# Retention attention taken in steps of 128 rows, with the scores of a step in two column halves and the turning products gathered once per pair of heads

**Profiler page.** One profiled execution on the slowest core, in us unless ns is written; L12 is line 12 of the kernel. 1 busy time (PEld: TensorE's weight loads), 2 busy tenths in 40 slices (PEclk: granted clock), 3 DMA queues, 4 the chain that ended last, 5 costly groups with the idle time before them and its releaser, 6 DMA issues.

```text
span 680.6 us, 13476 instructions
## 1 busy us (share of the span) xinstructions
PE 666.0 (98%) x4361; PEld 556.4 (82%) x4362; DVE 283.4 (42%) x603; ACT 213.1 (31%) x500; POOL 367.3 (54%) x227
## 2 busy tenths in 40 slices
PE   7999999999999999999999999999999999999997
PEld 6767777687888888888888888888998998998996
DVE  4666666682232332331432232345364076056041
ACT  2555555502222222222122122233533334244212
POOL 3655556147459999999999996988030010000000
PEclk9999999979999999999999999999999999999999
DMA  9998887206934334444344442351121002100102
GB/s 278 327 291 251 262 250 220 54 17 205 322 140 154 128 123 149 139 152 137 124 141 138 139 154 77 98 157 44 37 68 57 16 19 75 47 1 6 58 1 79
DMA packets 59065, 87.43 MB, mean 128 GB/s; under 512 B 5440, under 2 KB 32352, under 8 KB 58912
## 3 DMA queue, kind: packets, MB, share of 16 engines
q1 hardware_dynamic: 40736, 63.69, 30.1%
q0 software_dynamic: 3440, 11.27, 5.6%
q10 hardware_dynamic: 14848, 11.90, 5.6%
HBM read 70.84 MB, written 17.84 MB: 130 GB/s over the span
## 4 chain that ended last, share of the span: by engine, by line
PE 92%; DVE 4%; ACT 2%; DMA 1%; issue 1%; SPq 0%; DVEq 0%; ACTq 0%
PE ps L839 33%; PE ps L829 22%; PE ps L765 6%; PE ps L719 4%; PE ps L733 3%; PE ps L876 3%; PE ps L836 3%; PE ps L840 2%; PE ps L751 2%; PE ps L746 2%; PE ps L827 2%; PE ps L830 2%; PE ps L857 1%; PE ps L1017 1%; PE ps L698 1%; PE ps L932 1%
## 5 line engine op out<-in xcount | busy, mean ns | idle before, releaser
L622 POOL TENSOR_TENSOR w_lo<-stage,w_hi 128x1024 f32 x48 | 115.1, 2399 | 8.0 <-POOL w_hi L620 8.0
L620 POOL TENSOR_TENSOR w_hi<-stage,zero 128x1024 f32 x48 | 92.8, 1934 | 7.3 <-issue 7.3
L829 PE MATMUL ps<-w_lo,w_hi 128*128 128x288 f32 (+1 forms) x252 | 86.0, 341 | 0.0
L839 PE MATMUL ps<-w_lo,ht_hi 128*128 x184 | 72.8, 396 | 0.0
L839 PE MATMUL ps<-w_lo,xt_hi 128*128 x184 | 72.8, 395 | 0.0
L576 POOL TENSOR_TENSOR q_blocks<-q_in,consts_sb 64x576 f32<-64x576 f32 x30 | 42.1, 1402 | 49.1 <-PE ps L751 42.9
L1429 DVE TENSOR_TENSOR xt_lo<-ps,xt_hi 128x512 fp32r<-128x512 f32 x25 | 17.3, 691 | 121.2 <-ACT xt_hi L1103 121.2
L1116 ACT CAST ht_hi<-ps 128x512 fp32r<-128x512 f32 x50 | 26.9, 591 | 124.5 <-PE ps L876 124.5
L829 PE MATMUL ps<-w_hi,w_lo 128*128 128x288 f32 (+1 forms) x189 | 64.5, 342 | 0.0
L829 PE MATMUL ps<-w_hi 128*128 128x288 f32 (+1 forms) x189 | 64.5, 341 | 0.0
L839 PE MATMUL ps<-w_hi,ht_hi 128*128 x161 | 63.7, 396 | 0.0
(11 more groups left out here) (208 smaller groups left out, 1481.0 us busy)
## 6 DMA issues: line engine op xcount, KB each, us to landing
stage<-in_w SPq DMA_DIRECT2D x64, 512.0 KB, 3.6
y_slots<-y_sb ACTq DMA_DIRECT2D x24, 256.0 KB, 2.2
q_in<-in_q_t SPq DMA_DIRECT2D x16, 288.0 KB, 4.3
k_in<-in_k_t SPq DMA_DIRECT2D x16, 288.0 KB, 5.2
v_in<-in_v_n SPq DMA_DIRECT2D x16, 288.0 KB, 5.8
x_rows<-x_sb ACTq DMA_DIRECT2D x16, 288.0 KB, 3.5
out<-out_sb SPq DMA_DIRECT2D x16, 256.0 KB, 2.0
kn_in<-in_k_n SPq DMA_DIRECT2D x16, 240.0 KB, 5.1
```

The costliest lines, as they stand in the source:

```text
L620: nc.gpsimd.tensor_tensor(hi, stage[:, j % HP, :], zero[:, 0:1].broadcast_to([P, PIECE]), ALU.add).then_inc(hi_done, 1)
L622: nc.gpsimd.tensor_tensor(lo, stage[:, j % HP, :], hi.bitcast(F32), ALU.subtract).then_inc(split_done, 1)
L829: nc.tensor.matmul(to, *p, start=False, stop=False)
L839: nc.tensor.matmul(to, *p, start=False, stop=False)
```

**Starting point.**

| what | value |
| --- | --- |
| time, median of 3 | 682.12 us (680.86 to 684.03) |
| the profiled execution's span | 680.6 us |
| TensorE busy | 666.0 us (98%) |
| VectorE, ScalarE, GpSimd busy | 283.4, 213.1, 367.3 us |
| chain that ended last, TensorE's share | 92% |
| scores, 192 products (L719) | 46.7 us busy |
| turning products, 192 (L765) | 45.5 us busy |
| moved by DMA | 87.43 MB |

**Reference program.**

```python
# q, k, v: (4, 8, 576, 64); causal decay attention, one gamma per head
scores = scale * q @ k.T
gamma  = 1 - 2 ** (-5 - arange(8)); rel = pos[:, None] - pos[None, :]
ret    = scores * where(rel >= 0, gamma ** rel, 0)
x      = heads side by side of (ret @ v)                  # (4, 576, 512)
# mixture: one of 8 experts per token, kept from the token before when
# sigmoid(x @ w_local) >= 0.5
logits = x @ w_gate; e = argmax(logits) or the expert before
x      = softmax(logits)[e] * (relu(x @ w1[e]) @ w2[e])   # w1 512x1024, w2 1024x512
# gated unit
h = relu(x @ w_in); u, v = halves of h; v_n = layernorm(v)
out = (u * (w_spatial @ v_n + b_spatial)) @ w_out         # (4, 576, 512)
```

**Change tried.** The attention's steps get 128 rows, so a pair takes 4 steps of 128 and a last one of 64 (5, not 6). The score product of a step is cut in two with 64 stationary columns each, which write the two halves of the partitions. A pair's output is collected in one buffer of 576 columns; its turning products, still 6 of 96 rows, are issued together after the second step of the next pair, into two PSUM banks, and ScalarE copies them out in two pieces of 3 x 137 columns (six of 137 before). GpSimd scales the last 64 columns of q in operations of their own. VectorE's parts of the weight split move from the third and fifth step of a pair to the last one and the first one of the next; ScalarE's move from the first two steps to the last two. The decay tables grow with the step. The weights of both experts are still loaded and split in this stage.

```diff
+STEP = 128
...
+    R = STEP
+    RN = -(-S // R)
+    REM = S - (RN - 1) * R
+    MAIN = (RN - 1) * R
...
-    kn_in = place("kn_in", [C, 2, NC, P], F32)
-    v_in = place("v_in", [C, HP, NC, P], F32)
+    kn_in = place("kn_in", [R, 2, RN - 1, P], F32)
+    v_in = place("v_in", [R, HP, RN, P], F32)
...
-    x_turned = place("x_turned", [P, 2, C], F32)
+    x_turned = place("x_turned", [P, 2, S], F32)
...
-        score_ps = ps[0:C, 0:3, 0:2 * C]
-        out_ps = ps[:, 3:5, 0:C]
-        turn_ps = [ps[0:C, 5, 0:P + G], ps[0:C, 7, 0:P + G]]
+        score_ps = ps[0:R, 0:3, 0:2 * R]
+        out_ps = ps[:, 3:5, 0:R]
+
+        turn_ps = [ps[0:C, bank, 0:(NC // 2) * (P + G)].rearrange("p (c w) -> p c w", c=NC // 2) for bank in (5, 7)]
...
+        EARLY = 2
+        STEPS = [(i, b2, hp, c) for i in range(B // 2) for b2 in range(2) for hp in range(HP) for c in range(RN)]
+
+        def scale_q(eng, u, hp, h, first, end):
+
+            d = slice(h * DH, (h + 1) * DH)
+            t = slice(first * R, min(end * R, S))
+            n, wide = (1, REM) if first == RN - 1 else (end - first, R)
+            return eng.tensor_tensor(
+                q_blocks[d, u, h, t].rearrange("p (c t) -> p c t", c=n),
+                q_in[d, u, t].rearrange("p (c t) -> p c t", c=n),
+                q_decay_c[d, hp:hp + 1, 0:wide].broadcast_to([DH, n, wide]), ALU.mult)
...
-                sp.dma_start(kn_in[:, u, 0:NC - 1, :],
-                             k_n[ds(n, 1)].rearrange("a (c p) r -> p (a c) r", p=C)[:, 0:NC - 1, :]).then_inc(kn_here[u], 16)
-                sp.dma_start(v_in[:, hp, :, :], v_n[ds(n, 1)].rearrange("a (c p) r -> p (a c) r", p=C)).then_inc(v_here[hp], 16)
+                sp.dma_start(kn_in[:, u, :, :],
+                             k_n[ds(n, 1)][:, 0:MAIN, :].rearrange("a (c p) r -> p (a c) r", p=R)).then_inc(kn_here[u], 16)
+                if n == 0:
+                    sp.wait_ge(v_zeroed, 1)
+                sp.dma_start(v_in[:, hp, 0:RN - 1, :],
+                             v_n[ds(n, 1)][:, 0:MAIN, :].rearrange("a (c p) r -> p (a c) r", p=R)).then_inc(v_here[hp], 16)
+                sp.dma_start(v_in[0:REM, hp, RN - 1, :],
+                             v_n[ds(n, 1)][:, MAIN:S, :].rearrange("a p r -> p (a r)")).then_inc(v_here[hp], 16)
                 if n == 1:
                     sp.dma_start(consts[:, DECAYS - P:NCONST - P], consts_dram[:, DECAYS:NCONST]).then_inc(consts_in, 16)
                 if n:
-                    weights_in(*PAIRS[n - 1])
-            weights_in(*PAIRS[-1])
+                    weights_in(n - 1)
+            weights_in(NPAIRS - 1)
...
+                        for h in range(2):
+                            scale_q(nc.gpsimd, u, hp, h, RN - 1, RN).then_inc(q_scaled, 1)
+
+                        pool.wait_ge(q_scaled, 4 * n + 4)
                         pool.wait_ge(kn_here[u], 16 * (4 * i + 2 * half + hp // 2 + 1))
                         nc.gpsimd.tensor_tensor(
-                            k_dec[:, u, :, :], kn_in[:, u, 0:NC - 1, :],
-                            k_decay_c[:, hp:hp + 1, :].broadcast_to([C, NC - 1, P]), ALU.mult).then_inc(k_scaled, 1)
+                            k_dec[:, u, :, :], kn_in[:, u, :, :],
+                            k_decay_c[:, hp:hp + 1, :].broadcast_to([R, RN - 1, P]), ALU.mult).then_inc(k_scaled, 1)
                         pool.wait_ge(k_scaled, n + 3)
...
             def scores(i, b2, hp, c):
 
                 n = pair(i, b2, hp)
-                u, k = hp % 2, c % 3
+                m = steps_before(n) + c
+                u, k = hp % 2, m % 3
                 if c == 0:
                     pe.wait_ge(k_here[hp], 16 * (2 * i + b2 + 1))
-                    pe.wait_ge(q_scaled, 2 * n + 2)
+                    pe.wait_ge(q_scaled, 4 * n + 4)
                     if n == 0:
                         pe.wait_ge(first_q, 1)
-                if n == 0 and c == NC // 2:
+                if n == 0 and c == EARLY:
                     pe.wait_ge(first_q, 2)
-
-                pe.wait_ge(probs_ready, n * NC + c + 1)
-                nc.tensor.matmul(score_ps[:, k, :], k_in[:, hp, c * C:(c + 1) * C],
-                                 q_blocks[:, u, :, c * C:(c + 1) * C]).then_inc(scores_ready, 1)
+                if n == 0 and c == RN - 1:
+                    pe.wait_ge(first_q, 4)
+
+                pe.wait_ge(probs_ready, m + 1)
+                for first in range(0, width(c), DH):
+                    mm = nc.tensor.matmul(score_ps[first:first + DH, k, 0:2 * width(c)],
+                                          k_in[:, hp, c * R + first:c * R + first + DH],
+                                          q_blocks[:, u, :, c * R:c * R + width(c)])
+                mm.then_inc(scores_ready, 1)
...
-            def turn_and_logits(i, b2, hp, c):
-
-                n = pair(i, b2, hp)
-                k = c % 2
-                pe.wait_ge(out_copied, n * NC + c + 3)
-                if n or c:
-                    pe.wait_ge(rows_copied, n * NC + c)
-                if hp == 0 and c == 0:
+            def turn_and_logits(n, half):
+
+                hp, u = n % HP, n % 2
+                pe.wait_ge(out_copied, steps_before(n) + 2 + (-(-(S // 2) // R) if half == 0 else RN))
+                if n:
+                    pe.wait_ge(rows_copied, 2 * n + half)
+                elif half == 0:
                     pe.wait_ge(gate_in, 32)
                     pe.wait_ge(idents_ready, 1)
-                nc.tensor.matmul(turn_ps[k], x_turned[:, k, :], ident_gate[:, hp, :]).then_inc(turned, 1)
+                for c in range(NC // 2):
+                    t = half * (S // 2) + c * C
+                    mm = nc.tensor.matmul(turn_ps[half][:, c, :], x_turned[:, u, t:t + C], ident_gate[:, hp, :])
+                mm.then_inc(turned, 1)
 
             scores(*STEPS[0])
             scores(*STEPS[1])
             for m, (i, b2, hp, c) in enumerate(STEPS):
                 if m + 2 < len(STEPS):
                     scores(*STEPS[m + 2])
-                if c < NC - 1:
+                if c < RN - 1:
                     state_of(i, b2, hp, c)
                 output(i, b2, hp, c)
-                if m:
-                    turn_and_logits(*STEPS[m - 1])
-            turn_and_logits(*STEPS[-1])
+                n = pair(i, b2, hp)
+                if c == 1 and n:
+                    turn_and_logits(n - 1, 0)
+                    turn_and_logits(n - 1, 1)
+                if c == RN - 1 and n == NPAIRS - 1:
+                    turn_and_logits(n, 0)
+            turn_and_logits(NPAIRS - 1, 1)
...
-            def rows_of(i, b2, hp, c):
-
-                n = pair(i, b2, hp)
-                act.wait_ge(turned, n * NC + c + 3)
-                u = hp % 2
-                if c == 0:
-
-                    act.wait_ge(x_stored[u], 16 * (4 * i + 2 * b2 + hp // 2) + 1)
+            def rows_of(n, half):
+
+                b, hp, u = n // HP, n % HP, n % 2
+                act.wait_ge(turned, 2 * n + half + 1)
+                if half == 0:
+
+                    act.wait_ge(x_stored[u], 16 * (n // 2) + 1)
 
                     act.wait_ge(logits_added, n + 1)
-                nc.scalar.copy(x_sb[:, u, c, :], turn_ps[c % 2]).then_inc(rows_copied, 1)
-                if c == NC - 1:
-                    act.wait_ge(rows_copied, (n + 1) * NC + 1)
-                    act.dma_start(x_rows[ds((2 * i + b2) * S, S), hp * P:(hp + 1) * P].rearrange("(c p) d -> p c d", p=C),
+                nc.scalar.copy(x_sb[:, u, half * (NC // 2):(half + 1) * (NC // 2), :], turn_ps[half]).then_inc(rows_copied, 1)
+                if half:
+                    act.wait_ge(rows_copied, 2 * (n + 1) + 1)
+                    act.dma_start(x_rows[ds(b * S, S), hp * P:(hp + 1) * P].rearrange("(c p) d -> p c d", p=C),
                                   x_sb[:, u, :, 0:P]).then_inc(x_stored[u], 16)
...
             for m, (i, b2, hp, c) in enumerate(STEPS):
                 n = pair(i, b2, hp)
-                act.wait_ge(out_ready, n * NC + c + 1 + PRIME_OUT)
-
-                act.wait_ge(turned, n * NC + c + 1)
-                nc.scalar.copy(x_turned[:, c % 2, :], out_ps[:, c % 2, :]).then_inc(out_copied, 1)
-                if m:
-                    rows_of(*STEPS[m - 1])
-                if c < 2 and n:
-                    weights_hi(n - 1, c)
-                if c >= NC - 2 and n == NPAIRS - 1:
-                    weights_hi(n, c - (NC - 2))
-            rows_of(*STEPS[-1])
+                act.wait_ge(out_ready, m + 1 + PRIME_OUT)
+                if n >= 2 and c == 0:
+
+                    act.wait_ge(turned, 2 * (n - 1))
+                nc.scalar.copy(x_turned[:, n % 2, c * R:c * R + width(c)], out_ps[:, m % 2, 0:width(c)]).then_inc(out_copied, 1)
+                if c == 2 and n:
+                    rows_of(n - 1, 0)
+                    rows_of(n - 1, 1)
+                if n and c >= 3:
+                    weights_hi(n - 1, c - 3)
+            rows_of(NPAIRS - 1, 0)
```

(128 more changed lines are left out.)

11 lines of the change are left out of this document (1 added, 10 removed).

**Estimate beforehand.** TensorE was taken to bound the kernel where the change acts. Its terms were summed to about 6.65 us a pair, 1.0 less than 7.65, 16 us in all; with about 1 us given back, 667 us, range 661 to 676.

**Effect.** The kernel now needs 0.56% less time.

The changed kernel takes 677.45 us (median; 676.77 to 679.97), the kernel before 682.12 us. The ratio is 0.9944, with a 95% interval of 0.9927 to 0.996. That is faster, but by a third of the 15 us forecast and just outside the range. The profiled execution has a span of 675.4 us.

What follows compares the result with a forecast made beforehand.

Steps and rivals of the forecast that it cites:

- TensorE bounds the attention before the change: Attention, 60 to 100 us: TensorE has work under way for all of 40.00 us, VectorE for only 26.32.
- The two halves of the score product run side by side: Score products: both halves overlap, so a full step's scores take 0.56 us at most, likelier 0.50, and the last 0.27.
- The strongest way to slower: Score halves stream one after the other, adding 1.9 us a pair, 31 in all: about 697 us; chance of slower 0.04.
- TensorE's own work falls from 7.65 to 6.65 us a pair: Attention steps: a pair's products on TensorE take 1.0 us less, 16 us in all, nearly all on the path.
- The five terms for the changed kernel: Per pair on TensorE: scores 2.3 us, state 0.7, reading state 0.75, masked products 1.5, turns 1.6 to 1.86.
- What is given back: After the last step: last pair's turns and weight split, about 1 us; at pair boundaries a state update can wait, unsized.
- The transfers wait a little, and are no new bound: Steady stretch: transfers, 257 GB/s before, would need some 295, about what full DMA engines show; a little waiting expected.

**Why the prediction was off: the saving on TensorE was real, and a wait behind VectorE took most of it back.**

The prediction was 667 us, with a range of 661 to 676. The main cause of the measured 677.45 us: in the changed kernel TensorE waits 1.33 us at almost every boundary between two pairs of heads, for a state copy on VectorE that is queued behind a piece of the weight split. (ScalarE makes the high part of a piece, VectorE then subtracts it to get the low part.) VectorE's piece starts 0.65 us late, because ScalarE's high part was moved to the same place, and so begins during GpSimd's scaling of the next pair's q, where it takes 1.34 us and not 0.69: in every trace a piece that began during a GpSimd instruction ended 0.55 us after it. With nothing but ScalarE's high parts moved back to the first two steps of a pair, the kernel took 658.69 us and not 677.45, a pair 6.08 us and not 7.44, and the wait was gone: the piece then began 0.34 us ahead of GpSimd and took 0.68 us.

Point by point:

- *TensorE bounds the attention before the change.* Right: it was busy for 40.00 of 40.00 us between 60 and 100 us. After the change it no longer was (32.03 us), until the high parts were moved back (39.94 us).
- *The two halves of the score product run side by side.* Right. A full pair of halves, 256 columns each, occupies TensorE for 0.44 us (from 81.31 to 81.75 us in the changed kernel), where 192 columns took 0.42 before. The strongest way to slower, halves that stream one after the other, would have made a full step's scores twice as long. The Trainium skill, page "TensorE: Matmul & The Clock Gate", Part 3, says that products on different column groups of the array overlap; the trace agrees, with the 0.44 us.
- *TensorE's own work falls from 7.65 to 6.65 us a pair.* Too cautious, and wrongly added. The five terms for the changed kernel (2.3, 0.7, 0.75, 1.5 and 1.6 to 1.86 us) sum to 6.85 to 7.11 us, not 6.65. That saves 9 to 13 us and not 16, and the forecast would have been 670 to 675 us. The slip went the way in which the terms themselves were off, so it is luck that 6.65 lies nearer to what was measured. I took a full step's scores at 0.50 us (measured 0.44), the turns at 0.27 to 0.31 (six in 1.57 us, 0.26 each) and the other products at their old cost or by columns, though a full step of state, reading, masked and score products took 0.98 us in all (80.33 to 81.31), where my terms sum to 1.19. The stream without waits is 6.08 us a pair, and was 7.69 before: 1.6 us, 16 times, is 26 us. With the high parts early the kernel is 24 us faster than the kernel before (658.69 beside 682.93 us).
- *What is given back: about 1 us for the last pair's tail, and nothing for VectorE's two pieces at the pair's boundary.* This is the step that failed. The prediction says that a state update can wait for the pieces (VectorE's part of the weight split) there, but gives that wait no term in the sum. It was 1.33 us at 13 boundaries and 0.68 us at the last, 17.9 us in the list of waits, more than the whole saving that was forecast. Two things were missed. The prediction names VectorE's pieces but not ScalarE's, on whose result they depend: the low part can't start before the high part is made, and both had been put around the short last step. And it gives no length for a piece, though the trace before had two kinds, 0.68 us, and up to 1.50 us where a GpSimd instruction was under way. Holding GpSimd back until the piece was done brought it to 0.69 us, the wait to 0.25 us, and the kernel to 668.84 us.
- *The transfers wait a little, and are no new bound.* Right as to the bound, and TensorE doesn't wait for them in the steady stretch at all: they carried 264 GB/s in the changed kernel, and 324 GB/s once the wait was gone, with TensorE busy throughout.
- *Balance.* The first addition to the logits comes at the same time in both traces (22.21 us, 22.17 before). Over the next 13 distances from pair to pair 3.6 us are gained (96.68 us, 100.26 before), and another 0.95 us from there to the last addition, two pairs on (9.60 us, 10.55 before). So the last addition comes 4.5 us sooner (128.49 us, 132.98 before), and the time fell by 4.7 us.

What the order of the split costs depends on the steps around it. The same order put into the kernel before, with its 96-row steps, cost nothing (683.23 us beside 682.93): there the piece began 0.14 us ahead of GpSimd and took 0.69 us, and the two state products that frame the copy are 1.17 us apart, with a turning product between them. In the changed kernel the turns are gathered behind the second step, and without a wait the two products are only 0.79 us apart. No run tells which of these differences matters more. But the theory that the queue position alone makes the wait is wrong. Moving VectorE's pieces under the gathered turns, the cure that it suggests, gave 667.23 us, since both pieces then began during GpSimd instructions and took 1.8 us each, and TensorE waited 0.68 us for another state update behind the second.

The first pair also starts later after the change (first state product at 10.84 us, 8.63 before), because its v transfer waits until unused rows of v are cleared. Clearing them first brought the product to 9.58 us and left the time at 677.75 us: the second pair's q, whose scaling then waited for the decay table, is scaled hardly sooner (from 11.39 us, 11.47 in the changed kernel).

Not run: the 128-row steps, the halved scores and the gathered turns one without the others. How the 1.6 us of the stream divide between them is known only from the distances in the traces.

**What to carry to other kernels.**

When a change shortens the steps of the bounding engine, lay out one boundary with every engine's queue in order, and ask of each small piece in front of the critical copy what it waits for itself and what runs beside it. A piece that two engines hand on (high part, then low part) should have several steps between its halves; here, moving ScalarE's half three steps ahead was worth 19 us. Take the length of an operation from the rows in which its neighbours are as they will be, not from its mean. For a subtraction of two SBUF tensors on VectorE, ask which GpSimd instruction is under way at the moment it begins: a start a few tenths of a us earlier halved it here. And add the terms of a forecast up again before you name the sum.

**What the runs showed of the hardware.**

- VectorE's subtraction of two SBUF tensors (128 x 512, f32) takes 0.67 to 0.69 us when GpSimd rests as it begins, and also when GpSimd starts 0.14 or 0.34 us after it. When a GpSimd multiplication is under way as it begins, it ends 0.55 to 0.56 us after that instruction does, which made 1.28 to 1.34 us in the changed kernel, 1.50 us in the kernel before and up to 1.79 us with the pieces under the turns. The masks, which read their scores from PSUM, take 0.41 us beside a busy GpSimd and 0.41 to 0.42 us beside a resting one. The Trainium skill, page "GPSIMD Engine Reference", in its table of the engine's facts, says that the two engines share SBUF interfaces and that VectorE instructions with two SBUF inputs contend; the trace agrees where GpSimd's instruction came first, with 1.78 us in place of 0.69.
- With the v rows cleared first, after a stretch of 2 us without a product (12 to 14 us) and one with products for 1.14 us, TensorE's granted clock was 0.50 for the next 2 us, its level of 1.2 GHz, and four records of score products took 1.13 us, 0.65 us at full clock. In the changed kernel TensorE had products for 1.12 and 1.05 us of the same two stretches, and the clock stayed at 1.00. So an earlier start before a fixed wait can be given back with interest: in that one profile the last addition to the logits came 1.5 us later (130.03 for 128.49 us), though the first state product came 1.3 us sooner.
- Six f32 products of 137 columns with a new stationary tile each, issued back to back, took 0.26 us each, and 0.31 us when spread between other products.
